# Attention: the first product of the inverse's refinement moved to GpSimd, and both products cut into chunks

**Profiler page.** One profiled execution on the slowest core, in us unless ns is written; L12 is line 12 of the kernel. 1 busy time (PEld: TensorE's weight loads), 2 busy tenths in 40 slices (PEclk: granted clock), 3 DMA queues, 4 the chain that ended last, 5 costly groups with the idle time before them and its releaser, 6 DMA issues.

```text
span 971.7 us, 17966 instructions
## 1 busy us (share of the span) xinstructions
PE 915.8 (94%) x6799; PEld 812.2 (84%) x6799; DVE 454.1 (47%) x712; ACT 410.5 (42%) x625; POOL 388.1 (40%) x230
## 2 busy tenths in 40 slices
PE   1789999989999999999999999999999999999996
PEld 1578988878898668988899989998988889898986
DVE  4979999999874412447522222222313130313130
ACT  5888988778572422232222232321322131213121
POOL 6648565765744247716527726700010101010101
PEclk9999999999999999999999999999999999999998
DMA  9714552552392375435244436120100101000000
GB/s 236 141 42 90 101 107 59 123 116 59 94 281 91 120 252 189 147 106 172 71 151 148 155 107 205 42 59 17 42 25 27 40 3 63 0 33 1 33 1 33
DMA packets 160151, 91.81 MB, mean 94 GB/s; under 512 B 128576, under 2 KB 152896, under 8 KB 160064
## 3 DMA queue, kind: packets, MB, share of 16 engines
q1 hardware_dynamic: 146336, 66.42, 25.6%
q10 hardware_dynamic: 10656, 14.69, 4.8%
q0 software_dynamic: 3072, 9.49, 2.5%
HBM read 71.77 MB, written 18.81 MB: 93 GB/s over the span
## 4 chain that ended last, share of the span: by engine, by line
PE 76%; DVE 12%; ACT 4%; issue 4%; POOL 2%; SPq 0%; DMA 0%; ACTq 0%; DVEq 0%; POOLq 0%
PE psum L1995 20%; PE psum L1949 12%; PE psum L1927 12%; PE psum L2007 10%; PE psum L427 7%; PE psum L1763 3%; PE psum L1830 3%; PE psum L1789 3%; DVE wfold_half L1613 2%; PE psum L1781 1%; DVE arena L1290 1%; PE psum L1800 1%; PE psum L1747 1%; DVE arena L1213 1%; PE psum L1697 1%
## 5 line engine op out<-in xcount | busy, mean ns | idle before, releaser
L1995 PE MATMUL psum<-x2t,ring 128*128 128x512 f32 x864 | 197.5, 390 | 0.7 <-DVE arena L1597 0.7
L1995 PEld LDWEIGHTS psum<-x2t,ring 128*128 128x128 f32 x864 | 161.9, 188 | 34.5 <-DVE arena L1597 1.0
L427 PE MATMUL psum<-arena 128*128 128x128 f32 x925 | 126.1, 278 | 30.5 <-DVE arena L1213 19.8
L834 POOL DMA_INDIRECT out_dram<-arena x24 | 23.1, 962 | 316.2 <-ACT arena L1191 316.2
L427 PEld LDWEIGHTS psum<-arena 128*128 128x128 f32 x925 | 106.7, 142 | 44.1 <-POOL arena L663 19.6
L1927 PE MATMUL psum<-ring,f_xt 128*128 x558 | 135.7, 396 | 3.2 <-DVE f_xt L1603 3.0
L1949 PE MATMUL psum<-ring,f_ht 128*128 x744 | 137.0, 338 | 0.0
L1949 PEld LDWEIGHTS psum<-ring,f_ht 128*128 128x128 f32 x744 | 128.2, 188 | 0.2
L1651 DVE TENSOR_TENSOR ab_f<-psum,a_sb 128x512 f32<-128x512 f32 x48 | 33.2, 692 | 201.5 <-ACT a_sb L1181 201.5
L1927 PEld LDWEIGHTS psum<-ring,f_xt 128*128 128x128 f32 x558 | 102.6, 188 | 25.0 <-issue 4.3
L2007 PE MATMUL psum<-wfold_half,ab 128*128 128x384 f32 x576 | 102.8, 336 | 0.0
(11 more groups left out here) (178 smaller groups left out, 1375.4 us busy)
## 6 DMA issues: line engine op xcount, KB each, us to landing
stage<-in_moe_w_dram SPq DMA_DIRECT2D x16, 1536.0 KB, 7.5
y_dense<-arena ACTq DMA_DIRECT2D x31, 194.0 KB, 2.5
arena<-x_by_expert ACTq DMA_DIRECT2D x28, 194.0 KB, 2.4
arena<-in_a_re_dram SPq DMA_DIRECT2D x24, 192.0 KB, 3.8
arena<-in_a_im_dram SPq DMA_DIRECT2D x24, 192.0 KB, 4.0
arena<-in_q_dram SPq DMA_DIRECT2D x24, 192.0 KB, 2.7
arena<-in_k_dram SPq DMA_DIRECT2D x24, 192.0 KB, 3.6
arena<-in_v_dram SPq DMA_DIRECT2D x24, 192.0 KB, 3.9
```

Of the source, the lines that this page charges most:

```text
L427: return nc.tensor.transpose(psum[:, bank, c0:c0 + P], src, ident)
L1995: last = mm(psum[:, bank, :], m_half[m][x][:, kc, j * P:(j + 1) * P], x2t[y][:, kc, :], start=(kc == 0 and x + y == 0), stop=(kc == KC - 1 ...
```

**Starting point.**

| | before |
|---|---|
| time, median of 3 runs | 968.16 us (966.84 to 968.67) |
| span of the profiled execution | 971.7 us |
| PE busy | 915.8 us (94%) |
| PEld busy | 812.2 us (84%) |
| DVE busy | 454.1 us (47%) |
| ACT busy | 410.5 us (42%) |
| POOL busy | 388.1 us (40%) |

**Reference program.**

```python
def _attn_ref(q, k, v, a_re, a_im):
    mag = np.sqrt(a_re * a_re + a_im * a_im)
    scale = np.minimum(mag, 0.999) / (mag + 1e-06)
    a_re_n, a_im_n = (a_re * scale, a_im * scale)
    for t in range(S):
        ar, ai = (a_re_n[:, :, t, :, None], a_im_n[:, :, t, :, None])
        new_re = ar * S_re - ai * S_im
        new_im = ar * S_im + ai * S_re
        kv = np.einsum('bhd,bhe->bhde', k[:, :, t], v[:, :, t])
        S_re, S_im = (new_re + kv, new_im)
        y[:, :, t] = np.einsum('bhd,bhde->bhe', q[:, :, t], S_re)
    return y.astype(np.float32)

def reference(**kwargs):
    attn_out = _attn_ref(**attn_kwargs)      # batch 4, heads 8, sequence 768, head size 48
    x = np.ascontiguousarray(attn_out.transpose(0, 2, 1, 3)).reshape(B * S, H * D)
    x = _moe_ref(x=x, **moe_kwargs)          # 8 experts, 384 -> 1024 -> 384, best expert of each row
    return _moe2_ref(x=x, **moe2_kwargs)     # ((x @ w1) * (x @ w2)) @ w3 @ w_out
```

**Modification.** GpSimd makes the first product of the refinement (`seed_error`) in three chunks of 128x512, for unit n+1 in the last step of unit n, ahead of its turn of that step's queries. VectorE makes only the second product, a chunk at a time, the first chunk at the end of that step and the others one step later each. The queries' factor is made a chunk at a time as well, one step ahead of its use. GpSimd's long addition and long product of 128x1152 (`add_squares`, `ratio_seed`) are issued in three parts of 128x384 each. ScalarE's copy of the end values (`prod_end`) goes from the first step of the next unit to the last step of its own. At the end of the attention the loads of `m3` come ahead of the load of `m_out`, and wait for less.

```diff
@@ -165,6 +165,7 @@
         s4 = [s4_even, cols(take(ND), ND)]
         a2, th, qp, kp = [unit_rows(t) for t in (a2_flat, th_flat, q_flat, k_flat)]
         cp, w1u, sn, cs = [[unit_cols(t) for t in pair] for pair in (m2_f, w1_f, sn_f, cs_f)]
+        w2u = unit_cols(w2_f)
 
         def dense(t):
             return t.rearrange("p (i h d) -> p i h d", i=K, h=H)
@@ -538,12 +539,13 @@
             sp.wait_ge(kt_done, K * (U - 1))
             sp.wait_ge(qt_done, K * (U - 1))
             sp.wait_ge(pend_done, U - 1)
-            sp.wait_ge(inv_done, U)
+            sp.wait_ge(inv_done, K * (U - 1))
             sp.wait_ge(a2t_done, K * U)
             sp.wait_ge(phase_done, K * U)
-            sp.dma_start(mo_late, m_out.rearrange("(j p) c -> p j c", p=P)).then_inc(mo_loaded, 16)
             for i in range(EARLY, EARLY + M3_BUFS):
                 load_m3(i, m3_late)
+            sp.wait_ge(inv_done, K * U)
+            sp.dma_start(mo_late, m_out.rearrange("(j p) c -> p j c", p=P)).then_inc(mo_loaded, 16)
 
             sp.wait_ge(bad_ready, 1)
             with sp.If(sp.value_load(bad[0:1, 0:1], min_val=0, max_val=1) > 0):
@@ -665,11 +667,18 @@
 
             def add_squares(m):
                 pool.wait_ge(sq_done, 2 * m + 2)
-                nc.gpsimd.tensor_tensor(s1, s1, s2, ALU.add).then_inc(m2_done, 1)
+                for i in range(K):
+                    part = slice(i * DM, (i + 1) * DM)
+                    last = nc.gpsimd.tensor_tensor(s1[:, part], s1[:, part], s2[:, part], ALU.add)
+                last.then_inc(m2_done, 1)
 
             def ratio_seed(m):
                 pool.wait_ge(unit_e, m + 1)
-                nc.gpsimd.tensor_tensor(ratio_of(m)[0], raw_a(m)[1], ratio_of(m)[0], ALU.mult).then_inc(r0_done, 1)
+                for i in range(K):
+                    part = slice(i * DM, (i + 1) * DM)
+                    seed_m = ratio_of(m)[0][:, part]
+                    last = nc.gpsimd.tensor_tensor(seed_m, raw_a(m)[1][:, part], seed_m, ALU.mult)
+                last.then_inc(r0_done, 1)
 
             def unit_th(i):
                 return th_flat[:, i * BANK:(i + 1) * BANK]
@@ -691,9 +700,13 @@
                 first_sum(n)
                 second_sum(n)
 
+            def seed_error(n, i):
+                if i == 0:
+                    pool.wait_ge(isq_done, 3 * n + 3)
+                nc.gpsimd.tensor_tensor(w2u[:, i], cp[n % 2][:, i], w2u[:, i], ALU.mult).then_inc(inv_err, 1)
+
             def root_prod(n, i):
-                if i == 0:
-                    pool.wait_ge(inv_done, n + 1)
+                pool.wait_ge(inv_done, K * n + i + 1)
                 nc.gpsimd.tensor_tensor(cp[n % 2][:, i], cp[n % 2][:, i], w1u[n % 2][:, i], ALU.mult).then_inc(prod_done, 1)
 
             def turn_q(n, i):
@@ -746,15 +759,17 @@
                 if k == 0:
                     root_prod(0, 0)
                     ratio_seed(1)
-                    root_prod(0, 1)
-                    root_prod(0, 2)
-                elif i == 0 and n < U:
+                if i == 2 and n + 1 < U:
                     for x in range(K):
-                        root_prod(n, x)
+                        seed_error(n + 1, x)
                 if k < K * U:
                     turn_q(n, i)
+                    if i < K - 1:
+                        root_prod(n, i + 1)
                 if k == 0:
                     sum_angles(1)
+                if i == 2 and n + 1 < U:
+                    root_prod(n + 1, 0)
                 if i == 2 and p < U:
                     first_sum(p)
                 if i == 0 and 0 < n < U - 1:
@@ -771,6 +786,8 @@
             route_consts()
             sum_angles(0)
             add_squares(1)
+            for x in range(K):
+                seed_error(0, x)
             for k in range(0, K * U + 1):
                 step(k)
             tag_rows(B - 1)
@@ -893,7 +910,7 @@
                 S.activation(w1_f[n % 2], w1_f[n % 2], ACT.Exp, scale=-0.5).then_inc(isq_done, 1)
                 act.wait_ge(isq_done, 3 * n + 2)
                 if n:
-                    act.wait_ge(inv_done, n)
+                    act.wait_ge(inv_done, K * n)
                 S.activation(w2_f, w1_f[n % 2], ACT.Square, scale=2.0).then_inc(isq_done, 1)
 
             def turn_abs(n):
@@ -983,6 +1000,8 @@
                     whole_turns(*divmod(prepared(k - 1)[-1], K))
                 if k >= 2:
                     rows_out(k - 2)
+                if i == 2 and n < U:
+                    prod_end(n)
                 if i == 0:
                     if 0 < n < U:
                         cosines(n)
@@ -1017,8 +1036,6 @@
                         key_rows(k - 1)
                 if k == 0:
                     ratio_check(1)
-                if i == 0 and n < U:
-                    prod_end(n)
                 if i == 1:
                     if k >= PICKED + 1 and (k - PICKED - 1) % C == 0:
                         exp_logits((k - PICKED - 1) // C)
@@ -1250,17 +1267,14 @@
                 V.scalar_tensor_tensor(sn[n % 2][:, i], sn[n % 2][:, i], ROUND, by_pair(psum[:, phase_bank(n, i), :]), ALU.subtract, ALU.subtract
                                        ).then_inc(turn_done, 1)
 
-            def inverse(n):
-                dve.wait_ge(isq_done, 3 * n + 3)
-                V.tensor_tensor(w2_f, m2_f[n % 2], w2_f, ALU.mult).then_inc(inv_err, 1)
-                dve.wait_ge(inv_err, n + 1)
-                V.scalar_tensor_tensor(w1_f[n % 2], w2_f, 3.0, w1_f[n % 2], ALU.subtract, ALU.mult).then_inc(inv_done, 1)
+            def inverse(n, i):
+                dve.wait_ge(inv_err, K * n + i + 1)
+                V.scalar_tensor_tensor(w1u[n % 2][:, i], w2u[:, i], 3.0, w1u[n % 2][:, i], ALU.subtract, ALU.mult).then_inc(inv_done, 1)
 
             def weigh_inputs(n, i):
                 k0 = chunk_at(n, i)
                 dve.wait_ge(k_done, k0 + 1)
-                if i == 0:
-                    dve.wait_ge(inv_done, n + 1)
+                dve.wait_ge(inv_done, k0 + 1)
                 V.tensor_tensor(by_pair(psum[:, K_BANK, :]), by_pair(psum[:, K_BANK, :]), w1u[n % 2][:, i], ALU.mult).then_inc(km_done, 1)
                 dve.wait_ge(q_done, k0 + 1)
                 dve.wait_ge(prod_done, k0 + 1)
@@ -1424,10 +1438,13 @@
                     ratio(1)
                     scan(1, 0)
                     turn_k(0, 0)
+                    inverse(0, 1)
                     clear_y()
                 elif k < K * U:
                     weigh_inputs(n, i)
                     turn_k(n, i)
+                    if i < K - 1:
+                        inverse(n, i + 1)
                 if k:
                     for a in prepared(k):
                         scan(*divmod(a, K))
@@ -1446,7 +1463,7 @@
                     if n:
                         ratio(p)
                 if i == 2 and m < U:
-                    inverse(m)
+                    inverse(m, 0)
                 if k == K * U - 2:
                     judge()
                     dve.wait_ge(okay_sum, 1)
@@ -1464,7 +1481,7 @@
             ends(0)
             fold_cols(0, m3t_early)
             fold_cols(1, m3t_early)
-            inverse(0)
+            inverse(0, 0)
             unit_check(1)
             for k in range(0, K * U + 1):
                 step(k)
```

**Effect.** The edit cost 2.1% of the run time.

| | before | after |
|---|---|---|
| time, median | 968.33 us (966.84 to 968.67) | 989.36 us (985.75 to 990.22) |
| span of the profiled execution | 971.7 us | 986.8 us (its time 988.56 us) |
| POOL busy | 388.1 us | 426.2 us |
| DVE busy | 454.1 us | 452.0 us |

The ratio is 1.021, with a 95% interval of 1.0195 to 1.0226: slower by 21 us, outside the predicted range. GpSimd has 38 us more work, and VectorE, for which this was done, has 2 us less.

A forecast was written before the change was run, and what follows sets the result against it. It took TensorE as nearly the bound where the change acts (busy 92.36 of 96 us, then 32.53 of 37). Terms -1.5 - 2 - 3 + 4.5 = -2 us gave 966.0 us, range 960.5 to 972.0.

The forecast's parts named there:

- GpSimd's extra 3.8 us a unit: On GpSimd, three chunk products at about 1280 ns each; charged only behind row stores, 4.5 us lost in all.
- VectorE is spared 16.9 us of product: Between 71 and 204 us, seven wide products of mean 2420 ns leave VectorE; little more than TensorE's idle 3.6 and 4.5 us can return.
- The wait of 4.06 us at 175 us: VectorE's product, begun while GpSimd was multiplying, no longer waits; 2 us counted, as a GpSimd chunk now stands ahead.
- the three units with row stores: GpSimd's 3.8 us behind its row stores puts the queries' turn later than the scores began; about 1.5 us each, 4.5 lost.
- The start gains 1.5 us: At 32.56 us, a 1.75 us product gives way to one 1.28 us chunk, 0.5 us; waiting for one second-product chunk, 1 us.
- The other units, bound by TensorE: Six units elsewhere in the attention, limited by TensorE, were given a gain of 0.5 us each, 3 us.
- The strongest way to the other side: GpSimd releases scores in most units, longer runs hold up VectorE; 1 us lost in each of seven units, 975 us; slower 0.25.

**Why the prediction was wrong.**

The main cause of the 21 us is what GpSimd took on. Made there in three chunks, ahead of the turn of the queries, the first product cost 10.0 us when it was moved alone (977.76 against 967.79 us), and gave back 10.2 us when it alone was put back on VectorE (979.17 against 989.36 us). The rest: the new order of the queries' factor on GpSimd, alone, cost 6.7 us (974.49 us), and undoing VectorE's chunks of the second product gave back 4.3 us (985.09 us). Together 10.0 + 6.7 + 4.3 = 21.0 us; the parts were measured on two different kernels, so that this fits so closely is partly luck.

The step of the prediction that failed is its price for GpSimd's extra 3.8 us a unit: it charged them only behind the row stores, 4.5 us in all, and counted on gains from VectorE's spared time everywhere else. In its place, the moved product made TensorE wait for the turn in most units, and the move alone cost 10.0 us.

Point by point:

- *VectorE is spared 16.9 us of product, of which a little comes back.* The step from spared work to spared time failed. With all of the change but the second product in one piece, VectorE's busy time was 437.9 us against 454.1 before, 16.2 us less, about as predicted, and the kernel took 985.09 us; with the move alone it was 442.6 us, 11.5 less, and the kernel took 10.0 us longer. In the kernel of the change even the sparing was lost: VectorE's busy time fell by 2 us only. Both products in one piece had taken 37.6 us of VectorE in the attention; the second alone, in chunks, took 41.1 us. Half of its 24 chunks took 0.85 us or less; the three that met GpSimd's runs behind row stores took 19.3 us. The Trainium skill warns in "Perfetto Trace Analysis", section "Optimizing Scalar/DVE Operations", that offloading between the two engines might not help, as they share an SBUF read port; the trace agrees as far as the move alone goes, where VectorE's second product, beside a busier GpSimd, took 3083 ns in the mean against 2356 before.
- *The wait of 4.06 us at 175 us goes, worth 2 us.* Such waits grew instead. Behind the row stores VectorE's chunk took 5.41, 8.71 and 5.14 us in three places of the trace after (in a fourth, at 282.04 us, it took 0.79). The 8.71 us one delayed scans, seed, product, turn and scores in a row.
- *Only the three units with row stores pay, 1.5 us each, for the later turn.* Where it applied, this was nearly right in size: there are two such units and not three, since the last unit has no next one whose product GpSimd would make, and in them the scores waited 2.28 and 2.01 us for the turn, 4.3 us against the 4.5 counted. The error was to give all other places nothing. The scores waited for GpSimd's turn 10.5 us in all, in eight places, against 1.3 us before: 3.7 us of it in the last step of four units without row stores, since GpSimd, which works in order, stood 19.2 us idle ahead of the product in such units, waiting for ScalarE's square while the turn was queued behind it, and 2.5 us in two second steps. With the turn put ahead of the product and nothing else changed, the waits were 2.5 us, all in second steps, and the time 980.54 us, 8.8 us less.
- *The start gains 1.5 us, 0.5 of it by the shorter product and 1 by waiting for one chunk of the second product only.* The start did gain: the first scores began at 48.1 instead of 50.7 us, and the fifth chunk's still at 99.5 instead of 100.3 us; from the sixth on the kernel was behind. The first product had no part in it: moved alone, it put the first scores at 51.4 us. The chunk had the 1 us (49.1 us with the second product in one piece), and the order of the queries' factor, which alone put them at 48.6 us, had been given nothing.
- *The other units, bound by TensorE, gain 0.5 us each, 3 us.* They did not: the loss was 0.7 us at the sixth chunk, 8.4 at the thirteenth and 16.3 at the nineteenth.
- *The order of the queries' factor* had no term in the sum, and was worth 6.7 us. Before, its chunks lay in a gap of GpSimd ahead of the turn; in the new order the second and third stand in the full stretch behind it, ahead of the long addition and product that ScalarE and the next turn wait for. The trace of this order alone doesn't show the turn late, as the scores waited 1.3 us for GpSimd in all, as before; it shows VectorE held up longer beside GpSimd's chunks (5.64 against 4.42 us for one operation, 0.97 against 0.17 for another). That these make up the 6.7 us was not measured apart.
- *The strongest way to the other side* named this mechanism, the turn late in most units and VectorE held up by longer runs, but at 1 us for each of seven units. It was 21 us over seven, 3 us each. The error was to price a loaded in-order engine by the length of the added operation, and not by what it adds to everything queued behind it on both engines.
- The long operations in three parts changed nothing: alone, 967.68 against 968.62 us, a ratio of 0.9991 (0.9979 to 1.0003).

The order of the weight loads at the attention's end wasn't tried by itself; the sum above leaves little room for it.

**What to carry to other kernels.**

An engine that is idle for half of the time can still be full where it counts: before moving work to it, read what is queued behind the new work in that stage and who waits for it, and whether the new work itself must wait for something. Less busy time on an engine is not less time of the kernel: the kernel with 16.2 us less of VectorE's was 16.5 us slower. And chunks placed ahead of short work that starts a long chain (here the scans) put a hold-up of a chunk into that chain, as the one of 8.71 us did.

**What the runs showed of the hardware.**

VectorE's operations with their inputs in SBUF waited for GpSimd's, while those with an input in PSUM showed no such waits: the 128x512 turns from PSUM took 0.68 us in the mean in both traces. The Trainium skill has this in "SBUF — State Buffer", section "Who interferes with whom", as an exclusive lock on a shared pair of ports, held for a whole instruction. The traces agree on the lock, but show two ways in which it is handed over. Where GpSimd had not just sent row stores, VectorE got in after one operation of GpSimd's: the chunk at 222.41 us took 1.67 us between two of GpSimd's, and the second of those was stretched to 1.72 us. Where GpSimd had just sent row stores by indirect DMA, VectorE in most places waited until the whole run of GpSimd was over, up to eight operations: 8.71 us for a chunk that takes 0.79 at best. VectorE, and then GpSimd, in the timeline of after, in a place without row stores:

```profile
222.41 1.67 DVE L1272 SCALAR_TENSOR_TENSOR arena<-arena 128x512 f32<-128x512 f32 x1
...
222.25 1.28 POOL L721 TENSOR_TENSOR arena<-arena 128x512 f32<-128x512 f32 x1
223.48 1.72 POOL L722 TENSOR_TENSOR arena<-arena 128x512 f32<-128x512 f32 x1
```

In the attention of all eight traces, from 20 us on, every hold-up of a VectorE operation of 512 or more columns that outlasted one of GpSimd's instructions lay behind such row stores. The reverse does not hold. In two places VectorE got in after one operation though row stores stood just ahead: at 282.04 us of the trace after, and in this place of the kernel with the first product back on VectorE:

```profile
272.31 0.96 POOL L741 DMA_INDIRECT x_by_expert<-arena  x1 [0.30 <-issue]
273.30 1.27 POOL L721 TENSOR_TENSOR arena<-arena 128x512 f32<-128x512 f32 x1
274.28 0.85 DVE L1270 SCALAR_TENSOR_TENSOR arena<-arena 128x512 f32<-128x512 f32 x1
274.52 1.74 POOL L722 TENSOR_TENSOR arena<-arena 128x512 f32<-128x512 f32 x1
```

So the row stores go along with the long hold-ups but don't always bring one, and what decides isn't shown by any run here.
